# Retention, expert and dense layers in one kernel: the order of work at attention's start and at its border to the experts

### Which function is being tuned?

```python
# 1: decayed linear attention; B, H, S, D = 2, 8, 768, 64
state = gamma * state + k[t] (outer) v[t]
y[t] = scale * q[t] @ state            # x = y as (1536, 512)
# 2: mixture of experts; 8 experts, 512 -> 1024 -> 512, capacity 384
expert = argmax(x @ w_gate);  weight = softmax(x @ w_gate)[expert]
pos = rank of the token among those of its expert;  kept if pos < capacity
x = weight * (relu(x @ w1[expert]) @ w2[expert])   # 0 if not kept
# 3: dense layer, 512 -> 2048 -> 512
h = x @ w_in;  out = (h * sigmoid(h)) @ w_out
```

### What was edited?

Five things change. (1) The load of the first tile's queries and keys is cut in two halves by columns, each with its semaphore, and the second tile's loads no longer wait for it. The gate's weights and the capacity come as columns of the constants instead of by two DMAs of ScalarE. (2) Of the last tile, VectorE works out five of the seven small operations that GpSimd did. (3) TensorE places the first half of the gathered rows ahead of the last `transpose_x`; the second half and the products of the last tile go by halves of x, and the id products of tiles 9 and 10 come behind them. (4) ScalarE clears the tails of `up_ps` ahead of the last `weigh_rows`, and reads the pass count after the copies of x. (5) VectorE moves half of one weight split behind the id table, and counts passes with two operations fewer.

```diff
-                    sp.dma_start(loaded(t)[:, 0:2, :].rearrange("p s n -> p (s n)"), qkv[t, :, 0:2 * DM]
-                                 ).then_inc(qk_in[t], 16)
+                    if t == 0:
+                        for i in range(2):
+                            cs = slice(DM // 2 * i, DM // 2 * (i + 1))
+                            sp.dma_start(loaded(t)[:, 0:2, cs], qkv[t, :, 0:2 * DM].rearrange("p (s n) -> p s n", s=2)[:, :, cs]
+                                         ).then_inc(first_in[i], 16)
+                    else:
+                        sp.dma_start(loaded(t)[:, 0:2, :].rearrange("p s n -> p (s n)"), qkv[t, :, 0:2 * DM]
+                                     ).then_inc(second_in, 16)
...
-                if t == 1:
-                    sp.wait_ge(qk_in[0], 16)
                 load_tile(t)
...
+                under, tokens = below, token_at
+                if t == TILES - 1:
+                    pool.wait_ge(last_placed, 1)
+                    under, tokens = last_below, last_token
+                else:
...
-            act.dma_start(gate_w[:], w_gate.rearrange("(c p) e -> p c e", p=PART)).then_inc(gate_in, 16)
-            act.dma_start(cap_i[:], capacity[0:1, 0:1].to_broadcast([PART, 1])).then_inc(gate_in, 16)
...
-            weigh_rows(TILES - 1)
-
-            act.wait_ge(class_done, 1)
-            n_pass = act.value_load(passes[0:1, 0:1], min_val=EXPERTS, max_val=MOST)
...
+            act.wait_ge(xT_done, TILES)
             clear_tails(up_ps).then_inc(tails_cleared, 1)
+            weigh_rows(TILES - 1)
             copy_xT(0, 0)
             copy_xT(0, 1)
+            act.wait_ge(class_done, 1)
+            n_pass = act.value_load(passes[0:1, 0:1], min_val=EXPERTS, max_val=MOST)
...
+            def place_last():
+
+                t = TILES - 1
+                link(nc.vector.tensor_scalar(last_part[:], pos[:, t:t + 1], -(PART - 1) / 2, 1 / PART, ALU.add, ALU.mult))
+                link(nc.vector.tensor_scalar(last_round[:], last_part[:], ROUND, None, ALU.add))
+                nc.vector.tensor_scalar(last_below[:], last_round[:], -ROUND, -float(PART), ALU.add, ALU.mult)
+                link(nc.vector.tensor_scalar(last_whole[:], ct[:, C_PLACE:C_PLACE + TILES], last_round[:, 0:1], None,
+                                             ALU.is_equal))
+                pair = ct[:, C_PAIR + 2 * t:C_PAIR + 2 * t + 2]
+                nc.vector.tensor_tensor(last_token[:], last_whole[:].unsqueeze(2).to_broadcast([PART, TILES, 2]),
+                                        pair.unsqueeze(1).to_broadcast([PART, TILES, 2]), ALU.mult
+                                        ).then_inc(last_placed, 1)
...
             mark_rows(TILES - 1)
+            place_last()
...
-                link(nc.vector.tensor_scalar(stack[:, 0, :], n_e, -float(WIDE), 0.0, ALU.add, ALU.max))
-                nc.vector.tensor_copy(run[:, 0, 2, ZP:], stack[:, 0, :])
-                nc.vector.tensor_tensor(run[:, 0, 1, ZP:], n_e, stack[:, 0, :], ALU.subtract)
-                nc.vector.reduce_sum(stack[:, 1, :], over[:, :, 1:], AX.X)
-                link(nc.vector.reduce_sum(run[:, 0, 0, ZP:], over[:, :, 1:], AX.X))
+                beyond_first, more = run[:, 0, 2, ZP:], run[:, 0, 0, ZP:]
+                nc.vector.reduce_sum(more, over[:, :, 1:], AX.X)
+                link(nc.vector.tensor_scalar(beyond_first, n_e, -float(WIDE), 0.0, ALU.add, ALU.max))
+                link(nc.vector.tensor_tensor(run[:, 0, 1, ZP:], n_e, beyond_first, ALU.subtract))
...
             split_half(1, 1)
-            split_lo(2, 3)
+            split_half(2, 0)
             split_xT(0, 0)
             split_xT(0, 1)
             fill_ids()
+            split_half(2, 1)
...
             place_late(LATE, (2, 3))
+            place_gathered(0)
             transpose_x(TILES - 1)
-            place_late(LATE + 1, (0, 1))
             ranks(TILES - 1)
-            place_late(LATE + 1, (2, 3))
-            place_gathered()
+            place_late(LATE + 1)
+            for i in range(2):
+                place_gathered(1, (2 * i, 2 * i + 1))
+                place_late(TILES - 1, (2 * i, 2 * i + 1))
             for t in range(LATE, TILES - 1):
                 place_ids(t)
-            place_late(TILES - 1, (0, 1))
-            place_late(TILES - 1, (2, 3))
```

More of the change, by code:

```diff
@@ L76 @@
 C_PLACE = C_PAIR + 2 * TILES
-C_COLS = C_PLACE + TILES
+C_GATE = C_PLACE + TILES
+C_CAP = C_GATE + DC * EXPERTS
+C_COLS = C_CAP + 1
 ABSENT = 4096
@@ L80, with constants @@
 PLACES = EXPERTS * TILES
-def constants():
+def constants(w_gate, capacity):
     gamma = 1.0 - 2.0 ** (-5.0 - np.arange(HEADS, dtype=np.float64))
@@ L103, in constants @@
     ]
-    return np.concatenate(parts, axis=1).astype(np.float32)
+    parts = [part.astype(np.float32) for part in parts]
+    gate = w_gate.reshape(DC, PART, EXPERTS).transpose(1, 0, 2).reshape(PART, DC * EXPERTS)
+    return np.concatenate(parts + [gate, np.tile(capacity.view(np.float32), (PART, 1))], axis=1)
 def decays():
@@ L132, in packed, with build @@
     return both.transpose(0, 1, 3, 2, 4).reshape(n, steps // 2, PART, 4 * DM)
-def build(nc, qkv, decay, w_gate, experts, dense, capacity, consts, columns, out):
+def build(nc, qkv, decay, experts, dense, consts, columns, out):
     ctx = ExitStack()
@@ L148, in build @@
         ct = sb("ct", [PART, C_COLS])
-        gate_w = sb("gate_w", [PART, DC, EXPERTS])
-        cap_i = sb("cap_i", [PART, 1], I32)
         cap_f = sb("cap_f", [PART, 1])
@@ L194, in build @@
         over = sb("over", [PART, EXPERTS, NTHR])
-        stack = sb("stack", [PART, 2, EXPERTS])
         past = sb("past", [PART, MORE, EXPERTS])
@@ L235, in build @@
             token_at = sb("token_at", [PART, TILES, 2], on=early)
+            last_part = sb("last_part", [PART, 1], on=early)
+            last_round = sb("last_round", [PART, 1], on=early)
+            last_below = sb("last_below", [PART, 1], on=early)
+            last_token = sb("last_token", [PART, TILES, 2], on=early)
+            last_whole = sb("last_whole", [PART, TILES], on=early)
             by_expert = sb("by_expert", [PART, MARKS, EXPERTS, TILES * 2], BF16, on=early)
@@ L277, in build @@
         consts_in = sem("consts_in")
-        gate_in = sem("gate_in")
         setup_done = sem("setup_done")
@@ L288, in build @@
         gather_turn = sem("gather_turn")
-        qk_in = [sem(f"qk_in{i}") for i in range(EARLY)]
+        first_in = [sem("first_in0"), sem("first_in1")]
+        second_in = sem("second_in")
         tile_done = [sem(f"tile_done{i}") for i in range(LOADS)]
         marked = sem("marked")
+        last_placed = sem("last_placed")
         places = sem("places")
@@ L467, in mark_places @@
                 at = pos[:, t:t + 1]
[L468 to L476, removed]
+                under, tokens = below, token_at
[3 more added lines that the diff above has]
+                else:
+                    link(nc.gpsimd.tensor_scalar(part_of[:], at, -(PART - 1) / 2, 1 / PART, ALU.add, ALU.mult))
+                    link(nc.gpsimd.tensor_scalar(rounded[:], part_of[:], ROUND, None, ALU.add))
+                    nc.gpsimd.tensor_scalar(below[:], rounded[:], -ROUND, -float(PART), ALU.add, ALU.mult)
+                    link(nc.gpsimd.tensor_scalar(whole[:], ct[:, C_PLACE:C_PLACE + TILES], rounded[:, 0:1], None,
+                                                 ALU.is_equal))
+                    pair = ct[:, C_PAIR + 2 * t:C_PAIR + 2 * t + 2]
+                    link(nc.gpsimd.tensor_tensor(token_at[:], whole[:].unsqueeze(2).to_broadcast([PART, TILES, 2]),
+                                                 pair.unsqueeze(1).to_broadcast([PART, TILES, 2]), ALU.mult))
+                nc.gpsimd.tensor_scalar(low_mark[:, t % MARKS, :], columns_sb[:, 0:PART], under[:, 0:1], at,
                                         ALU.subtract, ALU.is_equal).then_inc(marked, 1)
@@ L479, in mark_places @@
                 nc.gpsimd.tensor_tensor(by_expert[:, t % MARKS, :, :], onehot[:, t, :].unsqueeze(2).to_broadcast(shape),
-                                        token_at[:].rearrange("p a n -> p (a n)").unsqueeze(1).to_broadcast(shape),
+                                        tokens[:].rearrange("p a n -> p (a n)").unsqueeze(1).to_broadcast(shape),
                                         ALU.mult).then_inc(marked, 1)
@@ L740, in prepare @@
                 nc.vector.tensor_scalar(table[:, 0:EXPERTS, 1], ct[:, C_IOTA:C_IOTA + EXPERTS], float(TILES), None, ALU.mult)
-                dve.wait_ge(gate_in, 32)
-                nc.vector.tensor_copy(cap_f[:], cap_i[:]).then_inc(cap_done, 1)
+                nc.vector.tensor_copy(cap_f[:], ct[:, C_CAP:C_CAP + 1].bitcast(I32)).then_inc(cap_done, 1)
             def mask_scores(t):
@@ L918, in find_experts @@
                 nc.vector.reduce_sum(pass_e[:], past[:], AX.X)
-                for i in range(2):
+                for i, row in enumerate((2, 0)):
```

(24 more changed lines are left out.)

### What does the profiler show before the change?

How to read it: one execution, slowest core, us unless ns; L and a number is a source line. 1 busy time by engine, 2 the same in 40 slices (tenths; PEclk the granted TensorE clock), 3 DMA queues, 4 the chain that set the end, 5 groups by cost and what they waited for, 6 DMA issues and landing times.

```text
span 516.4 us, 9231 instructions
## 1 busy us (share of the span) xinstructions
PE 497.3 (96%) x3188; PEld 427.2 (83%) x3188; DVE 330.5 (64%) x687; ACT 266.7 (52%) x565; POOL 114.3 (22%) x197
## 2 busy tenths in 40 slices
PE   5899989899999999999999999999999999999995
PEld 4687679799999999999788888888888888888884
DVE  3997879799898999998654344354345346335431
ACT  1334546778888788788543343353343334334220
POOL 1988670210201202189300000030000003000002
PEclk9999999899999999999999999999999999999999
DMA  7989566366665655755422222352222334200002
GB/s 240 399 273 395 201 226 235 136 249 221 234 209 224 254 185 201 250 190 207 155 91 83 81 82 86 117 189 97 82 81 82 105 141 162 83 0 1 0 0 83
DMA packets 15488, 81.78 MB, mean 158 GB/s; under 512 B 2933, under 2 KB 3317, under 8 KB 7008
## 3 DMA queue, kind: packets, MB, share of 16 engines
q1 hardware_dynamic: 12240, 75.02, 40.9%
q0 software_dynamic: 2400, 6.20, 3.2%
q10 hardware_dynamic: 816, 0.12, 0.2%
HBM read 76.71 MB, written 6.29 MB: 161 GB/s over the span
## 4 chain that ended last, share of the span: by engine, by line
PE 86%; DVE 5%; issue 3%; POOL 3%; DMA 1%; ACT 0%; POOLq 0%; DVEq 0%; SPq 0%; ACTq 0%
PE up_ps L1224 10%; PE acc_ps L1224 9%; PE up_ps L1217 9%; PE up_ps L1219 9%; PE up_ps L1218 9%; PE acc_ps L1217 8%; PE acc_ps L1218 8%; PE acc_ps L1219 8%; PE acc_ps L1225 4%; PE up_ps L1225 4%; PE sc_ps L1041 2%; DVE w_lo L849 2%; PE y_ps L1085 1%; PE tp_ps L1209 1%; DMA tile_in<-qkv 1%
## 5 line engine op out<-in xcount | busy, mean ns | idle before, releaser
L1015 DVE TENSOR_TENSOR act_out<-up_ps,act_out 128x512 f32<-128x512 f32 x48 | 33.2, 692 | 138.9 <-ACT act_out L709 138.9
L709 ACT ACTIVATE act_out<-up_ps 128x512 f32<-128x512 f32 x48 | 28.7, 598 | 156.7 <-PE up_ps L1219 156.7
L1224 PE MATMUL acc_ps<-h_two,w_hi 128*128 128x432 f32 x256 | 83.4, 377 | 2.0 <-DVE h_two L965 1.9
L1224 PE MATMUL up_ps<-x_two,w_hi 128*128 128x432 f32 x256 | 83.3, 376 | 0.3 <-issue 0.3
L849 DVE TENSOR_TENSOR w_lo<-stage,w_hi 128x512 fp32r<-128x512 f32 x116 | 80.1, 691 | 0.0
L670 ACT CAST w_hi<-stage 128x512 fp32r<-128x512 f32 x128 | 77.1, 614 | 0.0
L1217 PE MATMUL up_ps<-mid_hi,w_lo 128*128 128x512 f32 x192 | 76.2, 397 | 0.4 <-DVE h_two L1020 0.4
L1219 PE MATMUL up_ps<-mid_hi,w_hi 128*128 128x512 f32 x192 | 76.4, 398 | 0.0
L1218 PE MATMUL up_ps<-mid_lo,w_hi 128*128 128x512 f32 x192 | 76.2, 397 | 0.0
L1218 PE MATMUL acc_ps<-w_lo,h_two 128*128 128x512 f32 x192 | 75.6, 394 | 0.0
L1217 PE MATMUL acc_ps<-w_hi,h_two 128*128 128x512 f32 x192 | 75.5, 393 | 0.0
(11 more groups left out here) (162 smaller groups left out, 757.9 us busy)
## 6 DMA issues: line engine op xcount, KB each, us to landing
stage<-experts SPq DMA_DIRECT2D x32, 1024.0 KB, 4.8
stage<-dense SPq DMA_DIRECT2D x24, 1024.0 KB, 4.8
tile_in<-qkv SPq DMA_DIRECT2D x7, 1024.0 KB, 8.3
stage<-qkv SPq DMA_DIRECT2D x3, 1024.0 KB, 9.1
token_rows<-x_wt SPq DMA_DIRECT2D x12, 256.0 KB, 7.9
tile_in<-qkv SPq DMA_DIRECT2D x4, 512.0 KB, 5.0
rows<-token_rows,pick POOLq DMA_INDIRECT x18, 5.0
out_sb<-decay SPq DMA_DIRECT2D x1, 256.0 KB, 5.2
```

Of the source, the lines that this page charges most:

```text
L709: nc.scalar.activation(act_out[:, g % 2, :], up_ps[:, g % 2, :], ACT.Sigmoid).then_inc(sig_done, 1)
L1015: nc.vector.tensor_tensor(act_out[:, g % 2, :], up_ps[:, g % 2, :], act_out[:, g % 2, :], ALU.mult).then_inc(silu_done, 1)
L1224: mm(halves[:, :, 0:width], hi, two[:, :, 0:width], start=first, stop=False, skip_group_check=True)
```

### What were the times without the change?

| | before |
|---|---|
| median of three runs | 517.14 us |
| the profiled execution's own time | 518.25 us |
| its span | 516.4 us |
| TensorE matmul busy | 497.3 us (96%) |
| VectorE busy | 330.5 us (64%) |
| ScalarE busy | 266.7 us (52%) |
| GpSimd busy | 114.3 us (22%) |
| TensorE clock granted, mean | 0.996 |
| attention's last score product starts | 56.27 us |
| first expert product starts | 73.20 us |

### Did it help?

The kernel needs nearly the same time, 0.43% less.

| | before | after |
|---|---|---|
| median | 517.25 us (20 runs) | 515.40 us (20 runs) |
| lowest, highest | 516.51, 520.07 us | 511.76, 517.54 us |
| span of the profiled execution | 516.4 us | 512.2 us |
| mean granted clock in it | 0.996 | 0.999 |

The ratio of the runs is 0.9957, with a 95% interval of 0.9944 to 0.9970: faster by 0.43%, or 2.2 us. That is less than half a per cent. The profiled execution of after is one of the quicker ones (its own time is 513.98 us), so its span, 4.2 us shorter, shows more than the median does. A gain of 0.43% falls into the outcome "within 0.5%", which had the chance 0.39, and not into "faster by over 0.5%", which had 0.58.

A forecast was written before the change was run, and what follows sets the result against it. The prediction took TensorE to bound most of the kernel, with waits at the first two tiles and the border; 1.5 + 1.1 + 0.2 = 2.8 us gave 514.3 us, range 513.1 to 515.8 us.

The forecast's parts named there:

- 1.5 us from the start: First two tiles: earlier loads and constants end the second tile about 1.2 us earlier, the halved load gives 0.3 us.
- 1.1 from the border: Attention to first expert pass: five operations moved to VectorE end TensorE's 1.67 us wait; VectorE's first sum gains 1.1 us.
- 0.2 from the pass count: First expert pass, bound by VectorE: it loses two small operations there, worth 0.2 us.
- The mis-sized term: Border: the id table, ahead of ScalarE's 0.79 us clearing of the accumulator's tails, comes only some 0.7 us earlier.
- A rival: Start and border: unthrottled loads delay first values, five operations delay VectorE 1.1 us, first pass no earlier; 517.7 us.

### Why was the prediction right in its direction and too high in its gain?

**The main cause of the measured outcome is the border between attention and the first expert pass.** With the changes there alone (and the shorter pass count) the kernel ran at 0.9957 of the time of before, the same as with the whole change, 0.9957. With the changes to the start alone (the first loads, the constants and the capacity) it ran at 1.0002. In the traces of before and after, the time from VectorE's last scaled x to its first sum of the first expert pass went from 14.31 to 12.62 us.

The prediction added up 1.5 us from the start, 1.1 from the border and 0.2 from the pass count, 2.8 us in all and 514.3 us. The ratio gives 2.2 us, and the median is 515.40 us. That the time still fell into the forecast range is in part luck: the start's 1.5 us were missing, and a larger gain at the border and a clock that fell less, which no term stood for, made up for part of them.

**The prediction's step on the border held, and its size was low.** It was that GpSimd's operations for the last tile hold TensorE up by 1.67 us, that VectorE can do five of them meanwhile, and that 1.1 us reach VectorE's first sum. GpSimd's last mark ended at 69.86 instead of 72.59 us, and the border gave 1.7 us. Moved alone, the five operations gave 1.14 us at that sum, and the kernel ran at 0.9975 (0.9954 to 0.9995). With all other orders of the border as well, TensorE's own products ended earlier than the 71.3 us that the prediction took (the last id product starts at 70.46 and takes 0.25), and the first expert product then waited only for VectorE's part of x. ScalarE's clearing of the accumulator's tails did become the limit, as predicted: it ran from 72.10 to 72.89 us, ScalarE's copy of the first expert sums started as it ended, without a wait (before, the copy waited 0.41 us for TensorE), and VectorE's first sum followed at 73.22. The mis-sized term was the id table behind which the clearing stands: the prediction let it come 0.7 us earlier, and it came 1.42 us earlier (71.81 instead of 73.23), 1.20 if counted from the last scaled x.

**How the border's gain splits between its parts is not settled.** With only the orders of the border's work and the shorter pass count, and the five operations still on GpSimd, the kernel ran at 0.9968, and the border gave 0.31 us in the trace of one execution; the whole change without the five operations ran at 0.9957, although in its trace TensorE waited 1.77 us for GpSimd and the border took 15.00 us, longer than the 14.31 before. Its attention ended 0.62 us earlier than before, and VectorE's first sum came level with before (75.20 and 75.13 us). The intervals of these ratios are some 2 us wide, and overlap.

**The pass count gave what was forecast.** The time from the first sum to the last waiting product of the first pass went from 19.54 to 19.34 us, 0.2 us. In the traces of eight kernels it was 19.32 to 19.35 us with the shorter count and 19.50 to 19.54 without it.

**The step that failed is the start: 1.5 us were forecast and none arrived.** (With the changes there alone the interval of the ratio, 0.9980 to 1.0024, goes from 1.0 us gained to 1.2 us lost.) The reasoning was that the second tile's values, freed of their wait, come earlier, that the second tile so ends 1.2 us earlier, and that the halved load gives 0.3 us more. The values did come earlier (11.04 instead of 12.84 us), but three things were missed.

1. The halves put one more DMA issue ahead of the first tile's values: these were issued at 1.74 instead of 1.18 us and used at 7.25 instead of 6.75 (6.87 and 6.94 in two other traces with halves). The first half did not pay for it in the kernel after: the first scores began at 5.14 instead of 5.32 us. With the load whole again and nothing else changed, the values were used at 6.56 us, and the kernel ran at 0.9922 of before (0.9892 to 0.9951, six runs). That this is faster than the kernel after is likely but not shown: the intervals touch, and the two profiled executions differ by 0.3 us.
2. TensorE's products were slow for longer. The granted clock of these stretches is listed as 1.00, but the same 16 score products took 2.08 us or more in the first tile of every trace and 1.16 later. Before, the second tile's took 1.16 us at 10.46; after, they took 2.08 us at 11.10. With the load whole they took 1.16 us at 10.23. What ends the slow stretch is open. The late values and TensorE's idle time ahead of the first state product (1.12 us after, 0.45 before, 0.41 with the load whole) do not explain it: with the five operations back on GpSimd TensorE was idle for 1.49 us there and the second scores took 1.22, and with the start as before and the border changed it was idle for 0.43 and they took 1.61. So a part of what the start gives or takes differs from one execution to the next. The Trainium skill, "TensorE: Matmul & The Clock Gate", section "What's actually happening", says that the slow clock is the default and that activity releases it; the durations agree, and the listed clock does not show it here.
3. What is won at the start is partly taken back before the border. At the tenth tile the kernel before and the kernel after were level (scores at 46.56 and 46.43 us), and the kernel with the whole load led the one before by 1.88 us (44.68). Then ScalarE waits for the first expert's weights, and behind that wait stands the copy that TensorE needs:

```profile
48.82 1.04 ACT L613 CAST w_hi<-stage 128x1024 fp32r<-128x1024 f32 x1 [2.12 <-DMA stage<-experts]
49.77 0.26 ACT L593 COPY lT<-lt_ps 128x128 f32<-128x128 f32 x1
50.08 0.33 PE L1113 MATMUL lt_ps<-ct,lT 128*128 128x128 f32 x1 [0.62 <-ACT lT L593]
```

```profile
48.08 1.04 ACT L625 CAST w_hi<-stage 128x1024 fp32r<-128x1024 f32 x1 [3.26 <-DMA stage<-experts]
49.03 0.26 ACT L605 COPY lT<-lt_ps 128x128 f32<-128x128 f32 x1
49.34 0.33 PE L1137 MATMUL lt_ps<-ct,lT 128*128 128x128 f32 x1 [1.76 <-ACT lT L605]
```

The first three lines are the timeline of the kernel before, the others that of the one with the whole load. The lead of 1.88 us has become 0.74 by the next scores (51.09 against 51.83 us). In the trace with the five operations back on GpSimd a lead of 2.05 us became 0.61 at the same place. The prediction said that the tiles follow each other by TensorE's own work and that the gain carries to the border; this wait, 2.12 us of ScalarE, was in the trace of before and I had not weighed it.

**A rival was right in part.** The prediction's way to the other side was that the loads without their wait delay the first tile's values and that the first pass starts no earlier. The values were late, by 0.5 us, yet through the extra issue and not through the other loads' traffic: with the load whole, the second tile's loads still run beside and the values are early. The border's gain was not touched by it.

**The clock behind waits adds a part that I had not counted.** Over its runs the mean granted clock was 0.9958 before (35 runs) and 0.9972 after (20 runs); times a span of 516 us that is 2.2 and 1.4 us of full-speed work lost. With the border's changes alone it was 0.9977 (1.2 us), with those of the start alone 0.9954 (2.4 us), with the whole change but the five operations 0.9964, with the five operations alone 0.9970, with the orders alone 0.9972 and with the load whole 0.9987. So of the gain some 0.7 us are falls of the clock that came less often or lasted less, by these means. A reason can be seen in two traces: behind TensorE's wait for GpSimd's last marks, 1.67 us with the start's changes alone and 1.77 with the five operations back on GpSimd, the granted clock fell to 0.50, and the first of these borders took 1.17 us longer than the same border in the trace of before, where it did not fall behind 1.67 us. In the five traces where that wait was below 1 us it did not fall at the border. How often it falls over many executions, and so how much of the 0.7 us this is, no run isolates.

### What carries over to other kernels?

An issue put ahead of a load that others wait for delays it at once: here the values were issued 0.56 us later and used 0.3 to 0.7 us later than with one load. So halve a load only where the first half lets work begin that nothing else holds up. Before a gain at an early stage is carried to the end, look in every later stage for a wait on something that does not move with it, such as a weight load that another engine waits for ahead of a copy on the main path. And where marks or indices are made by the slowest engine at the end of a stage, give their small operations to an engine that is free just then: here five of 0.15 to 0.34 us moved one engine over were worth 1.1 us at the next stage's first sum, and took away the wait behind which the clock could fall.

### What did the runs show of the hardware?

VectorE's small operations with two inputs from SBUF can take several times as long while GpSimd runs a 1.04 us product; `neg_top`, with one input, kept its 0.15 us (at 14.86 in the kernel after, beside a `v_dec`). The timeline of the kernel before:

```profile
19.34 1.04 POOL L445 TENSOR_TENSOR v_dec<-stage,ct 128x512 f32<-128x512 f32 x1 [0.47 <-DMA stage<-qkv]
19.56 0.85 DVE L780 TENSOR_TENSOR onehot<-iota_u,top8i 128x8 bf16<-128x8 uint32 x1
20.34 1.04 POOL L454 TENSOR_TENSOR act_out<-out_sb,ct 128x512 f32<-128x512 f32 x1
20.44 0.96 DVE L785 TENSOR_TENSOR chosen<-chosen,onehot 128x8 bf16<-128x8 bf16 x1
21.32 0.68 DVE L767 TENSOR_TENSOR xT<-y_ps,out_sb 128x512 f32<-128x512 f32 x1
```

`onehot` ends at 20.41 and `chosen` at 21.40 us, just behind GpSimd's ends at 20.38 and 21.38. In the same tile of the kernel after GpSimd is through with the decay tables, and they take 0.17 and 0.16 us. TensorE waited 1.12 us for the `xT` behind them, and after it did not. That is why the kernel after, 1.2 us behind at the fourth scores (21.07 against 19.87 us), is level at the fifth (25.42 against 25.41). It had paid for the same meeting one tile earlier: there its `onehot` took 0.90 us at 15.19 and its `chosen` 0.96 at 16.13, and TensorE waited 0.86 us for the `xT` behind them, where before it did not wait. The Trainium skill, "SBUF — State Buffer", section "Who interferes with whom", says that VectorE and GpSimd share a pair of ports of which one holds all while the other waits; these ends agree.

And TensorE's clock fell behind a wait in some executions only. At the end of the first pass it fell to 0.50 behind 1.80 us in the one of before, and not behind 1.81 us in the one of after. At the border it fell to 0.50 behind 1.67 us with the start's changes alone, and not behind the same 1.67 us before; the border took 15.48 and 14.31 us.
